# Clearing unused rows from GpSimd, ordering the experts of the second round, and moving the routing by one unit

### Which function is being tuned?

```python
# q, k, v: (2, 8, 768, 64); local window of 16 plus one max key and one mean value per block of 32
a = softmax([where(|i - j| < 16, q k^T / 8, -1e9), q k_sum^T / 8 + log(32)])
x = (a @ [v, v_sum]) as (2, 768, 512)
# routing: 8 experts, w1 (8, 512, 1024), w2 (8, 1024, 512)
for each token s of a batch, in order:
    e = argmax(x[s] @ w_gate) if s == 0 or sigmoid(x[s] @ w_local) < 0.5 else e of the token before
    x2[s] = softmax(x[s] @ w_gate)[e] * (relu(x[s] @ w1[e]) @ w2[e])
# mixing: real part of a 2-D FFT over (sequence, features), then a channel MLP of width 2048
u = x2 + real(fft(fft(x2, axis=1), axis=2))
out = u + relu(layernorm(u) @ w_ch1) @ w_ch2
```

### What was edited?

- SyncE no longer clears the unused rows with direct DMAs whose row it reads from the table. GpSimd clears them with indirect DMAs: four after the scatter of batch 0, in a spare region where a tile has no rows to clear, and eight ahead of the scatter of batch 1.
- The routing steps of batch 0 are each a unit of attention later, and so is the conversion of the first expert's weights beside the last pair.
- The second round begins with the expert whose weights the first round has loaded last (`turn_order`), so that this expert is not loaded again if it has tiles left.
- GpSimd stores the first three tiles before it waits for the second table; in a tile the hidden rows are split before the second layer's weights; TensorE turns the rows of tile 4 after the second layer of tile 2, and ScalarE loads the rows of tile 5.
- The gate's weights and the row indices are columns of the late constants, one DMA instead of four.

```diff
 
-            sp.wait_ge(zero_set, 1)
-            clear_rows(0)
...
                 load_w2(e, c, w2_first[c])
             sp.wait_ge(scattered[0], 16 * ST)
-            sp.wait_ge(zeroed[0], 16 * E)
+            sp.wait_ge(zeroed[0], 16 * ROUND)
             for n in range(ROUND):
                 load_rows(n, xs_first[n])
-            for n in range(1, ROUND - 1):
+            for n in range(1, ROUND):
                 next_expert(n)
-            clear_rows(1)
-            next_expert(ROUND - 1)
             sp.wait_ge(table_ok, 2)
             sp.wait_ge(scattered[1], 16 * ST)
             sp.wait_ge(zeroed[1], 16 * E)
-            for n in (ROUND, ROUND + 1):
-                load_rows(n, xs_in)
-                sp.wait_ge(xs_in, 16 * (n - 1))
+            load_rows(ROUND, xs_in)
             with sp.Fori(ROUND, SLOTS) as n:
                 next_expert(n)
             loads = sp.value_load(table_i[0:1, T_LOADS:T_LOADS + 1], min_val=1, max_val=2 * E)
...
                 pool.wait_ge(gate_ok, b + 1)
-                if b:
-                    pool.wait_ge(zeroed[0], 16 * E)
                 for t in range(ST * b, ST * b + ST):
                     pool.indirect_dma_start(out=sorted_x[:, :], out_offset=bass.IndirectOffsetOnAxis(ap=pos_i[:, t:t + 1], axis=0),
                                             in_=xa[:, t, :], in_offset=None).then_inc(scattered[b], 16)
 
+            def clear_rows(r):
+
+                pool.wait_ge(zeros_ok, r + 1)
+                for j in range(E if r else ROUND):
+                    pool.indirect_dma_start(out=sorted_x[:, :], out_offset=bass.IndirectOffsetOnAxis(ap=empty_i[r][:, j:j + 1], axis=0),
+                                            in_=zero_row, in_offset=None).then_inc(zeroed[r], 16)
+
             scatter(0)
+            clear_rows(0)
+            clear_rows(1)
+            pool.wait_ge(zeroed[0], 16 * ROUND)
             scatter(1)
-            pool.wait_ge(table_ok, 2)
-            used = pool.value_load(table_i[0:1, T_USED:T_USED + 1], min_val=NT, max_val=SLOTS)
+
             def store_rows(n):
                 pool.wait_ge(y_sb, n + 1 + 1)
                 pool.sem_inc(waited, 1)
...
 
-            with pool.Fori(0, SLOTS - 1) as n:
+            for n in range(ROUND - 1):
+                store_rows(n)
+            pool.wait_ge(table_ok, 2)
+            used = pool.value_load(table_i[0:1, T_USED:T_USED + 1], min_val=NT, max_val=SLOTS)
+            with pool.Fori(ROUND - 1, SLOTS - 1) as n:
                 with pool.If(n + 1 < used):
                     store_rows(n)
             store_rows(used - 1)
...
                             exponentials(0)
-                        if last_pair and t >= ROUND - 1:
-                            upper_first(w1_hi, w1_raw, w1_first, w1_hi_ok, t - ROUND + 1)
+                        if last_pair and t >= ROUND:
+                            upper_first(w1_hi, w1_raw, w1_first, w1_hi_ok, t - ROUND)
 
...
             split_x(0)
-            upper_first(w1_hi, w1_raw, w1_first, w1_hi_ok, DC - 1)
+            for c in (2, 3):
+                upper_first(w1_hi, w1_raw, w1_first, w1_hi_ok, c)
             for c in range(DC):
                 upper_first(w2_hi, w2_raw, w2_first, w2_hi_ok, c)
...
                 split_x(n + 1)
+                if isinstance(n, int) and n == ROUND - 1:
+                    load_rows(ROUND + 1, ROUND + 1)
                 following = act.value_load(table_i[0:1, bass.ds(T_NEW + 1 + n, 1)], min_val=0, max_val=2 * E)
                 with act.If(0 < following):
 
@@ -766,16 +777,17 @@
                     split_w1(following)
                 if first:
                     exponentials(1)
-                else:
+                for half in range(2):
+                    act.wait_ge(hT_ps, 2 * n + half + 1)
+                    act.activation(hT_hi[:, 4 * half:4 * half + 4, :], bank[3 + half][:, :].rearrange("p (c n) -> p c n", c=4), ACT.Copy).then_inc(hhi_ok, 1)
+                if not first:
                     new = act.value_load(table_i[0:1, bass.ds(T_NEW + n, 1)], min_val=0, max_val=2 * E)
                     with act.If(0 < new):
 
                         act.wait_ge(w2_in, 16 * DC * new)
                         act.wait_ge(y_ps, n)
                         split_w2(new)
-                for half in range(2):
-                    act.wait_ge(hT_ps, 2 * n + half + 1)
-                    act.activation(hT_hi[:, 4 * half:4 * half + 4, :], bank[3 + half][:, :].rearrange("p (c n) -> p c n", c=4), ACT.Copy).then_inc(hhi_ok, 1)
+
             for n in range(ROUND):
                 tile(n, n == 0)
...
             def own_places(b):
 
                 r = slice(ST * b, ST * b + ST)
                 settle()
-                dve.scalar_tensor_tensor(zero_at, count, 1.0, const("place"), ALU.add, ALU.add)
+                dve.wait_ge(counts_in, b + 1)
+                dve.scalar_tensor_tensor(zero_at if b else facts[:, 4], count, 1.0, const("place"), ALU.add, ALU.add)
                 mark(dve.tensor_tensor(codeR[:, r], codeR[:, r], oh[:, b, 0:ST], ALU.mult))
 
             def sum_places(b):
 
                 r = slice(ST * b, ST * b + ST)
-                at = T_ZERO + E * b
-                settle()
-                dve.tensor_copy(table_i[:, at:at + E], zero_at[0:1, :]).then_inc(zeros_ok, 1)
+                settle()
+                if b:
+                    dve.tensor_scalar(empty_i[1], zero_at, const("lane"), None, ALU.add).then_inc(zeros_ok, 1)
                 mark(dve.tensor_reduce(slot_f[:, r], codeR[:, r], axis=AX.X, op=ALU.add))
 
...
+                if r == 0:
+                    dve.tensor_scalar(unspent[:, 1:E + 1], ending, float(ROUND), None, ALU.is_lt)
+                mark(dve.tensor_tensor_scan(facts[:, 1], present, present, 0.0, ALU.add, ALU.max))
+
+            def turn_order():
+
+                before = unspent[:, 1:E + 1]
+                settle()
+                dve.tensor_tensor(moved[:, 0], before, tiles, ALU.mult)
+                dve.tensor_tensor(moved[:, 1], before, present, ALU.mult)
+                dve.tensor_copy(total_tiles, ending[:, E - 1:E])
+                link(dve.tensor_tensor(moved[:, 2], closing, present, ALU.mult))
+                dve.scalar_tensor_tensor(facts[:, 3], before, ending[:, E - 1:E], facts[:, 3], ALU.mult, ALU.add)
+                dve.scalar_tensor_tensor(done_rows, before, facts[:, 1, E - 1:E], facts[:, 1], ALU.mult, ALU.add)
+                link(dve.tensor_reduce(shift, moved, axis=AX.X, op=ALU.add))
+                dve.tensor_scalar(facts[:, 3], facts[:, 3], shift[:, 0:1], None, ALU.subtract)
+                dve.tensor_scalar(loads_first, loads_before, facts[:, 1, E - 1:E], shift[:, 2:3], ALU.add, ALU.subtract)
+                link(dve.tensor_scalar(done_rows, done_rows, shift[:, 1:2], shift[:, 2:3], ALU.subtract, ALU.subtract))
+                dve.tensor_tensor(ending, facts[:, 3], tiles, ALU.add)
+                link(dve.tensor_scalar(facts[:, 1], done_rows, loads_before, None, ALU.add))
+                mark(dve.tensor_tensor(facts[:, 4], facts[:, 1], others, ALU.mult))
 
             def begin_and_end(r):
...
             def find_rows(r):
 
                 n = steps_of(r)
                 settle()
-                dve.tensor_tensor(entries[:, 3, 0:n], entries[:, 3, 0:n], entries[:, 1, 0:n], ALU.mult)
+                dve.tensor_tensor(entries[:, 3, 0:n], opens[:, 0:n], entries[:, 4 if r else 1, 0:n], ALU.mult)
+                if r == 0:
+                    dve.tensor_tensor(unfilled, unfilled, opens[:, 0:n], ALU.mult)
                 mark(dve.tensor_tensor(entries[:, 2, 0:n], entries[:, 2, 0:n], limit[:, 0:n], ALU.add))
 
             def write_steps(r):
@@ -1189,8 +1230,10 @@
                 by_kind = table_i[:, 0:4 * T_WIDTH].rearrange("p (j n) -> p j n", j=4)
                 settle()
                 if r:
-                    dve.tensor_scalar(table_i[:, T_USED:T_USED + 1], ending[0:1, E - 1:E], float(ROUND), None, ALU.add)
-                    dve.tensor_copy(table_i[:, T_LOADS:T_LOADS + 1], facts[0:1, 1, E - 1:E])
+                    dve.tensor_scalar(table_i[:, T_USED:T_USED + 1], total_tiles[0:1, :], float(ROUND), None, ALU.add)
+                    dve.tensor_copy(table_i[:, T_LOADS:T_LOADS + 1], loads_first[0:1, :])
+                else:
+                    dve.tensor_tensor(empty_i[0], unfilled, const("spare"), ALU.add).then_inc(zeros_ok, 1)
                 dve.tensor_copy(by_kind[:, :, lo:lo + n], entries[0:1, 0:4, 0:n]).then_inc(table_ok, 1)
 
             def place_rest():
...
-                elif (i, t) == (HP + 2, 0):
+                elif (i, t) == (HP + 2, 1):
                     own_places(0)
                     compare_counts()
-                elif (i, t) == (HP + 2, 1):
+                elif (i, t) == (HP + 2, 2):
                     run_filled()
                     sum_exponentials(0)
-                elif (i, t) == (HP + 2, 2):
+                elif (i, t) == (HP + 2, 3):
```

(66 more changed lines are left out.)

92 lines of the change are left out of this document (49 added, 43 removed).

### What does the profiler show before the change?

One profiled execution on the slowest core, in us unless ns is written; L12 is line 12 of the kernel. 1 busy time (PEld: TensorE's weight loads), 2 busy tenths in 40 slices (PEclk: granted clock), 3 DMA queues, 4 the chain that ended last, 5 costly groups with the idle time before them and its releaser, 6 DMA issues.

```text
span 683.3 us, 11346 instructions
## 1 busy us (share of the span) xinstructions
PE 632.5 (93%) x3276; PEld 536.5 (79%) x3277; DVE 372.5 (55%) x945; ACT 278.6 (41%) x601; POOL 115.1 (17%) x143
## 2 busy tenths in 40 slices
PE   4899998899969999998989999999999999999994
PEld 3799988888857778886724579998999899989993
DVE  4878579457645752355180476655444544454442
ACT  3588666444414531134002343454444344443430
POOL 5657444000301000001000222020000130000001
PEclk9999999759989999999879999999999999999997
DMA  6858535933656754114240450001000000010001
GB/s 159 166 128 172 114 76 193 367 127 115 233 196 252 239 195 159 62 31 154 70 146 0 185 185 0 1 1 47 0 1 1 31 15 0 0 46 0 0 0 46
DMA packets 63508, 66.86 MB, mean 98 GB/s; under 512 B 44080, under 2 KB 44208, under 8 KB 62448
## 3 DMA queue, kind: packets, MB, share of 16 engines
q1 hardware_dynamic: 59696, 55.89, 27.0%
q0 software_dynamic: 2480, 8.15, 3.3%
q10 hardware_dynamic: 1296, 2.38, 1.1%
HBM read 52.46 MB, written 13.95 MB: 97 GB/s over the span
## 4 chain that ended last, share of the span: by engine, by line
PE 70%; DMA 7%; issue 7%; SPq 6%; DVE 5%; ACT 3%; DVEq 1%; POOL 0%; ACTq 0%; POOLq 0%
PE bank L1931 19%; PE bank L1918 18%; PE bank L1807 9%; PE bank L1782 6%; DVE parts L1333 2%; PE bank L1858 2%; PE bank L1690 2%; DMA mid<-in_moe_w 2%; DMA arena<-in_q 2%; PE bank L1650 2%; SPq L436 1%; PE bank L1871 1%; PE bank L1882 1%; SPq L377 1%; SPq L437 1%
## 5 line engine op out<-in xcount | busy, mean ns | idle before, releaser
L1333 DVE TENSOR_TENSOR parts<-arena,parts 128x512 fp32r<-128x512 f32 (+1 forms) x144 | 103.5, 751 | 85.9 <-ACT parts L831 77.9
L1918 PE MATMUL bank<-parts 128*128 128x384 f32 x768 | 146.0, 338 | 2.1 <-DVE parts L1333 2.1
L1931 PE MATMUL bank<-parts 128*128 128x512 f32 x576 | 143.8, 394 | 0.5 <-DVE parts L1583 0.3
L1918 PEld LDWEIGHTS bank<-parts 128*128 128x128 f32 x768 | 135.3, 188 | 7.1 <-DVE parts L1333 2.8
L1931 PEld LDWEIGHTS bank<-parts 128*128 128x128 f32 x576 | 106.8, 188 | 21.4 <-DVE mid L1551 1.1
L1807 PE MATMUL bank<-parts 128*128 128x512 f32 x312 | 80.0, 415 | 11.3 <-DVE parts L1333 11.3
L1807 PEld LDWEIGHTS bank<-parts 128*128 128x128 f32 x312 | 61.6, 201 | 25.9 <-DVE parts L1333 8.9
L1782 PE MATMUL bank<-parts 128*128 128x512 f32 x312 | 77.2, 403 | 2.0 <-DVE parts L1333 2.0
L831 ACT ACTIVATE parts<-arena 128x512 fp32r<-128x512 f32 x64 | 40.4, 631 | 82.0 <-PE bank L1931 82.0
L1782 PEld LDWEIGHTS bank<-parts 128*128 128x128 f32 x312 | 59.0, 193 | 14.8 <-DVE parts L1333 1.8
L1333 DVE TENSOR_TENSOR parts<-bank,parts 128x512 fp32r<-128x512 f32 (+1 forms) x56 | 35.1, 648 | 35.7 <-ACT parts L821 23.5
(11 more groups left out here) (198 smaller groups left out, 796.8 us busy)
## 6 DMA issues: line engine op xcount, KB each, us to landing
mid<-in_moe_w SPq DMA_DIRECT2D x20, 512.0 KB, 5.2
arena<-in_moe_w SPq DMA_DIRECT2D x20, 512.0 KB, 5.6
sorted_x<-zero_row SPq DMA_DIRECT2D x16, 258.0 KB, 4.3
arena<-in_moe_w_ch SPq DMA_DIRECT2D x2, 2048.0 KB, 8.3
arena<-in_moe_w_ch SPq DMA_DIRECT2D x4, 1024.0 KB, 8.9
arena<-in_k SPq DMA_DIRECT2D x16, 192.0 KB, 3.1
arena<-in_q SPq DMA_DIRECT2D x16, 192.0 KB, 3.9
mid<-in_v SPq DMA_DIRECT2D x16, 192.0 KB
```

Source lines behind the costliest of these rows:

```text
L1333: return dve.tensor_tensor(out, whole, upper.bitcast(F32), ALU.subtract)
L1918: last = pe.matmul(bank[2 + f % 2][:, 0:GN], w[:, f % 2, r], x[:, par, c, :], start=(c == 0 and w is m1_hi and x is cT_hi), stop=(c == DC ...
L1931: last = pe.matmul(bank[4 + t][:, :], x[:, f % 2, r], w[:, f % 2, :], start=(f == 0 and x is g_hi and w is m2_hi), stop=(f == MC - 1 and w ...
```

### How long did it take before?

| | |
|---|---|
| median of 3 runs | 684.32 us (678.41 to 686.45) |
| the profiled execution | 685.22 us, span 683.3 us |
| TensorE matmul busy | 632.5 us (93%) |
| VectorE busy | 372.5 us (55%) |
| ScalarE busy | 278.6 us (41%) |
| GpSimd busy | 115.1 us (17%) |
| mean granted TensorE clock | 0.96 |
| expert weights, loads of 512 KB | 20 for w1, 20 for w2 |

### What was expected?

TensorE, busy for 93% of the span, was taken as the bound, so gains come only where it stands still. Terms -2 + 1.7 - 2.7 - 2.4 + 0.5 = -4.9 us from 684.3 gave 679 us, range 671 to 687.

### Did it help?

The edit saved 0.98% of the run time.

The change makes the kernel faster by 1.0%: 671.68 us against 679.58 us (medians of 20 executions each, run side by side on the same chips), ratio 0.9902, 95% interval 0.9878 to 0.9926. That is 6.7 us of 680 by the ratio, between 5.0 and 8.3; the two medians themselves lie 7.9 us apart. The three executions known beforehand (median 684.32 us) lay high among the 20.

A forecast was written before the change was run, and what follows sets the result against it.

The forecast's parts named there:

- The wait in the last attention pair: Last attention pair: ScalarE's 2.17 us idle for the first expert weights goes, -2 us; several more if the clock stays up.
- The step between the rounds: Between rounds: the table wait goes, but GpSimd's eight clears delay scatter and store; second layer starts later, +1.7 us.
- The saved load: Expert weights: one of five loads goes, with its stalls of 1.53 and 1.18 us before the two layers, -2.7 us.
- The order of the splits: Other two changes of expert: splitting hidden rows before the weights removes a 1.2 us stall at each, -2.4 us.
- More routing work and one split later: VectorE: a little more routing work and one split later, +0.5 us.
- The way to the other side: Between rounds: later clears, longer idle halves the next layer's clock, about 689 us; slower by over 1% given 0.10.

The follow-up runs named there:

- the second trace before: The kernel before the change, run once more with nothing changed, for a second trace: 680.46 us, ratio 0.9994.

### Why was the prediction right, and where its terms were off?

The prediction was a gain of 4.9 us from 684.3, so 679 us; measured is a gain of 6.7 us by the ratio (5.0 to 8.3), with medians of 679.6 and 671.7 us. The direction is right and the size nearly so; the time lies at the lower edge of the range (671 to 687), mostly because the three executions it was counted from were 4.7 us above the median of 20. It had put 0.50 on a change within 1% and 0.40 on faster by over 1%; the measured 0.98% is on the border. That the sum comes so near is in part luck: its terms of -2, +1.7, -2.7, -2.4 and +0.5 us measured, taken singly, -4.3 or nothing, +0.5 to +0.8, -1.6, -4.1 and nothing.

The main cause of the outcome: TensorE's stalls at the changes of expert go, tile 0 (the first tile of 128 rows of the experts' stage) begins 5.1 to 6.4 us sooner, and GpSimd's clears stand in the way of more. Taken singly in the changed kernel, the order of the splits is worth 4.1 us (undone, it takes 677.6 us), the load saved about 1.6 us (undone: 675.8 us, not clear of noise), and the eight clears on GpSimd cost 8.7 us (put back on SyncE, the kernel takes 664.95 us). What brings tile 0 forward is shown only from the other side: the late conversion alone, added to the kernel before, is worth 4.3 us and begins tile 0 at 138.6 us instead of 146.0 and 147.3, but neither it nor the later routing, undone alone in the changed kernel, takes tile 0 back there (141.0 and 139.8 us). The two undone together were not tried. The parts do not add up, since waits hide one another.

- **The wait in the last attention pair, put at -2 us, perhaps more with the clock.** The step was that ScalarE waits 2.17 us for the first weights, holds TensorE, and that the clock falls behind it. Its price was larger than said: the late conversion alone, added to the kernel before, takes 674.5 us, 4.3 us less. The part on the clock is not shown. The granted clock from 126 to 132 us is 0.55 in the first trace before and 1.00 with the late conversion, but it is 1.00 too in the second trace before, which has no such wait and still begins tile 0 late, and in the changed kernel with the wait put back. There, undoing the edit costs nothing (673.05 us). What the prediction left out is that the four clears of the first round now stand between the table and the rows: the last is issued at 124.34 us and lands 8.89 us later. Without them tile 0 begins at 136.8 instead of 140.9 us (139.8 to 141.0 in four more traces with them and a full clock there), though the time, 670.6 us, can't be told from the changed kernel's. That the load starts about when it did holds: 119.10 us before, 117.94 after.
- **The step between the rounds, put at +1.7 us.** Right in kind, smaller in size: from the second layer of tile 0 to that of tile 2 it is 0.5 to 0.8 us more than in the two traces before. GpSimd's eight clears come every 1.27 us and hold the scatter and the first store, as worked out: VectorE goes on 20.7 us after the first clear, against 21. The term came out too large because the hidden rows are now split first: the second layer begins 3.8 us after that, where the sum took 5 (7.6 before, and 7.6 again with the weights split first in the changed kernel). One part of the step was wrong: that the wait for the second table held VectorE in the kernel before. With that wait alone taken away it took 681.75 us, no less; the store was issued sooner but VectorE went on 6.1 us after it instead of 2.9, with SyncE's clears still to land.
- **The saved load, put at -2.7 us.** The stall before the first layer shrinks from 1.53 to 0.62 us and the one before the second, 1.18 us, is gone; 16 loads of each weight are seen for 20. Loaded again, TensorE stands for 3.50 us before the first layer of tile 4, which then takes 8.40 us, partly at the lower clock, instead of 5.75. That trace is of the slowest of nine executions; by the ratios the load was 1.6 us, not clear of noise.
- **The order of the splits (hidden rows before the second layer's weights), put at -2.4 us.** The two stalls were right (1.16 and 1.20 us when it is undone). Mis-sized was the term as a whole: it left out tile 2, where the old order makes the wait between the rounds 11.10 instead of 8.04 us. It measured 4.1 us.
- **More routing work and one split later, put at +0.5 us.** Not seen. The routing a unit of attention later takes 2.3 us off the last two intervals between attention pairs, but with the old units the kernel takes the same time (672.8 us), as the table and with it the rows come a unit sooner.
- **The way to the other side**, put at about 689 us without a working, was a longer idle between the rounds that lowers the clock. It did happen, with the clock at 0.62 from 183 to 194 us and 10.2 us at the lower level between the rounds, against 6.8 us in both traces before. It cost no 9 us: TensorE stood still for most of that time, the second layer there took 8.32 us before and 7.75 after, and the whole step grew by only 0.5 to 0.8 us.

### What carries over to other kernels?

Read a stall's price together with what comes next in that place: the same edit was worth 4.3 us where its wait came last, and nothing where a DMA came later. Take a second trace before a stall and the clock behind it are made one story: the second one here had the clock's fall and not the stall. Before work is put on an engine that is idle on the whole, look at what stands behind it in that engine's queue: eight issues of 1.27 us on GpSimd held a scatter, a store, VectorE and TensorE in turn, and moving them to the one other place tried in the same queue only changed who waited. Where the consumer of an engine's results can start on a quarter of one operand but cannot start without another, make the other one first.

### What did the runs show of the hardware?

- An indirect DMA of 128 rows holds GpSimd for 0.96 us and 0.30 us of issue, for scatters and clears alike, in 23 of the 24 issues on `sorted_x` after (the very first takes 1.15). It is not always so: with the eight clears last, two of them took 1.76 and 1.96 us. The landing varies far more: 8.89 us for a clear under the weights' load, 7.4 us up to the loads that wait for it with half of that load moved away, 7.32 us for the last of a scatter, and 3.4 and 3.2 us (medians of eight clears and six scatters) between the rounds of the changed kernel, where no weights load. The Trainium skill, "DMA: Bandwidth & Descriptors", section "Anatomy of one DMA — SWDGE (gpsimd) path", gives a DMA issued from GpSimd about 2.0 us and its bytes at 436 GB/s, an estimate of 2.6 us for 258 KB by that page. The traces come near that only where no weights load; the measurement decides.
- A stop of TensorE is not always followed by the lower of its two clock levels (2.4 and 1.2 GHz). Between the rounds, with a stop of 8.0 us, the lower level lasts 10.2 us in the trace after and 6.8 us in that of the changed kernel with the early conversion; with a stop of 2.71 us it lasts 3.4 us, and with one of 2.17 us the clock stays at 1.00. Beside the last attention pair the granted clock averages 0.55 over 6 us behind a stop of 1.81 us, and 1.00 behind one of 1.23 us. 24 matmuls take 5.75 us at the higher level and up to 8.6 us where part of them falls on the lower. The Trainium skill, "TensorE: Matmul & The Clock Gate", section "Part 1: The HAM clock gate", says that the clock follows how busy the engine has been lately; the traces between the rounds agree.
- One kernel's executions spread by as much as the change brings: 672.58 to 686.45 us for the kernel before. The clock goes with it: two executions of it took 675.57 us at a mean granted clock of 0.975 and 683.56 us at 0.963. Single traces of two kernels differed by 12.4 us where the medians differ by 7.9.
